# Three PSUM banks for the turned probabilities; a unit's two outputs in one bank

## What was changed

The turns use three banks in place of two (4, 5 and 7), so a turn waits for the low half of the turn three before it. Bank 7 had held the turned-back output, which moves into columns 256 to 383 of bank 6, behind the result of the values in columns 0 to 255. The values of a unit, which had waited for the copy of the unit before (`ot_done`), now wait for the scaling of its turned-back output (`on_done`); the turning back, which had waited for that scaling, no longer does.

```diff
--- before.py
+++ after.py
@@ -101,7 +101,9 @@
     WOVEN = dict(alpha=1, q=3, k=4, keys=5, scores=(3, 4), update=3, y=5)
     ALONE = dict(alpha=0, q=1, k=2, keys=3, scores=(5, 6), update=4, y=7)
 
-    B_SC, B_PT, B_AV, B_ON = (0, 2), (4, 5), 6, 7
+    B_SC, B_PT, B_AV = (0, 2), (4, 5, 7), 6
+
+    ON_AT = 2 * P
 
     B_T, B_X1 = 1, 3
     B_UP, B_ACC = (0, 2), (6, 7)
@@ -544,7 +546,7 @@
                     if n % 2 == 0 and j0 == 0 and u >= 2:
                         act.wait_ge(s["av_done"], b * UNITS + u - 1)
                     copy(probs_t[:, u % 2, HI, j0:j0 + nj, (n % 2) * P:(n % 2 + 1) * P],
-                         quad(B_PT[x % 2])[:, 0:nj, :]).then_inc(s["pt_hi"], 1)
+                         quad(B_PT[x % len(B_PT)])[:, 0:nj, :]).then_inc(s["pt_hi"], 1)
                 elif step == "values":
                     u = n
                     act.wait_ge(s["av_done"], b * UNITS + u + 1)
@@ -738,7 +740,7 @@
                     dve.wait_ge(s["pt_hi"], b * PTN + x + 1)
                     at = slice((n % 2) * P, (n % 2 + 1) * P)
                     low(probs_t[:, u % 2, LO, j0:j0 + nj, at], probs_t[:, u % 2, HI, j0:j0 + nj, at],
-                        quad(B_PT[x % 2])[:, 0:nj, :]).then_inc(s["pt_lo"], 1)
+                        quad(B_PT[x % len(B_PT)])[:, 0:nj, :]).then_inc(s["pt_lo"], 1)
                 elif step == "values":
 
                     u = n
@@ -755,7 +757,7 @@
                     dve.wait_ge(s["j_done"], b * UNITS + u + 1)
                     for sl in range(2):
                         e, i = tile_at(2 * u + sl)
-                        ins = vec.tensor_scalar(on[:, i, e * HD:(e + 1) * HD], psum[:, B_ON, sl * HD:(sl + 1) * HD],
+                        ins = vec.tensor_scalar(on[:, i, e * HD:(e + 1) * HD], psum[:, B_AV, ON_AT + sl * HD:ON_AT + (sl + 1) * HD],
                                                 rs[:, 2 * u + sl:2 * u + sl + 1], gw[:, i, e:e + 1],
                                                 ALU.mult, ALU.mult)
                     ins.then_inc(s["on_done"], 1)
@@ -972,10 +974,10 @@
                         pe.wait_ge(s["proj_lo"], b * PROJ + PROJ)
                     if j0 == 0:
                         pe.wait_ge(s["exp_done"], b * TILES + n + 1)
-                    if x >= 2:
-                        pe.wait_ge(s["pt_lo"], b * PTN + x - 1)
+                    if x >= len(B_PT):
+                        pe.wait_ge(s["pt_lo"], b * PTN + x + 1 - len(B_PT))
                     for j in range(nj):
-                        ins = nc.tensor.transpose(quad(B_PT[x % 2])[:, j, :],
+                        ins = nc.tensor.transpose(quad(B_PT[x % len(B_PT)])[:, j, :],
                                                   px[n % 2][:, (j0 + j) * P:(j0 + j + 1) * P], ident[:, :])
                     ins.then_inc(s["pt_done"], 1)
                 elif step == "values":
@@ -983,7 +985,7 @@
                     e, last_j = tile_at(2 * u + 1)
                     pe.wait_ge(s["pt_lo"], b * PTN + PT_LAST[2 * u + 1])
                     if u > 0:
-                        pe.wait_ge(s["ot_done"], b * UNITS + u)
+                        pe.wait_ge(s["on_done"], b * UNITS + u)
                     for j in range(last_j + 1):
                         lo_col = P if j == last_j else 0
                         for a in (HI, LO):
@@ -994,10 +996,8 @@
                 elif step == "back":
                     u = n
                     pe.wait_ge(s["ot_done"], b * UNITS + u + 1)
-                    if u > 0:
-                        pe.wait_ge(s["on_done"], b * UNITS + u)
                     for sl in range(2):
-                        ins = mm(psum[:, B_ON, sl * HD:(sl + 1) * HD], ot[u % 2][:, sl * P:(sl + 1) * P], twice[:, :],
+                        ins = mm(psum[:, B_AV, ON_AT + sl * HD:ON_AT + (sl + 1) * HD], ot[u % 2][:, sl * P:(sl + 1) * P], twice[:, :],
                                  start=True, stop=True)
                     ins.then_inc(s["j_done"], 1)
                 elif step == "turn_on":
```

## What the kernel has to compute

```python
for e in range(E):                      # 4 experts, head width 64
    q, k, v = x @ wq[e], x @ wk[e], x @ wv[e]
    scores = scale * (q @ k.transpose(0, 2, 1))
    scores = np.where(causal, -1e9, scores)
    a = softmax(scores)
    ye = a @ v @ wo[e]
    ...                                 # weighted by the gate, the best two of four
```

## Baseline

| | |
|---|---|
| median of 3 runs | 815.29 us (813.04 to 816.25) |
| profiled execution | 811.93 us, span 810.1 us |
| TensorE matmuls busy | 734.4 us, 91% of the span |
| VectorE busy | 502.4 us, 62% |
| ScalarE busy | 285.3 us, 35% |
| turns (L978), busy; idle before them | 54.5 us; 10.8 us |
| values (L990), busy; idle before them | 54.2 us; 5.9 us |
| granted TensorE clock, mean | 0.99 |

### Its profile

The page is one execution under the profiler, slowest core; times in us unless marked ns, Lnnn a source line. Parts: engine busy times, 40 slices in busy tenths (PEclk is TensorE's granted clock), DMA queues, the critical chain, the costliest instruction groups (busy, mean ns, idle before and its releaser), DMA issues.

```text
span 810.1 us, 18000 instructions
## 1 busy us (share of the span) xinstructions
PE 734.4 (91%) x6512; PEld 682.6 (84%) x6512; DVE 502.4 (62%) x1429; ACT 285.3 (35%) x725; POOL 95.1 (12%) x139
## 2 busy tenths in 40 slices
PE   2677898999999989999999989899999998999995
PEld 2566788999898978899898878799989987889995
DVE  3994788446665588645667478844676568854321
ACT  0113577321111477422111257622111157743110
POOL 9996000010000000000000000001000000000000
PEclk9989999999999999999999999999999999999998
DMA  9995300003544300002353410000442030000000
GB/s 182 168 179 103 75 1 1 2 18 51 83 66 65 100 2 2 1 1 54 45 99 47 96 41 1 1 2 21 66 73 40 13 88 1 1 2 1 21 20 19
DMA packets 123122, 37.48 MB, mean 46 GB/s; under 512 B 118512, under 2 KB 118752, under 8 KB 123024
## 3 DMA queue, kind: packets, MB, share of 16 engines
q1 hardware_dynamic: 116512, 25.58, 20.2%
q0 software_dynamic: 3344, 10.23, 4.1%
q10 hardware_dynamic: 3168, 0.39, 0.5%
HBM read 25.17 MB, written 4.72 MB: 37 GB/s over the span
## 4 chain that ended last, share of the span: by engine, by line
PE 70%; DVE 10%; issue 6%; SPq 6%; ACT 5%; DMA 2%; DVEq 0%; ACTq 0%; POOL 0%; POOLq 0%
PE psum L1048 19%; PE psum L1061 18%; PE psum L941 5%; PE psum L990 4%; PE psum L944 3%; PE psum L978 3%; PE psum L1021 3%; PE psum L896 2%; PE psum L880 2%; DVE x_all L615 2%; PE psum L860 2%; SPq L358 2%; DVE nm L733 2%; ACT x_all L502 2%; SPq L350 2%
## 5 line engine op out<-in xcount | busy, mean ns | idle before, releaser
L1048 PE MATMUL psum<-qk,w 128*128 128x256 f32 x1296 | 184.3, 286 | 0.0
L1061 PE MATMUL psum<-w,qk 128*128 128x384 f32 x864 | 179.6, 344 | 0.2
L1048 PEld LDWEIGHTS psum<-qk,w 128*128 128x128 f32 x1296 | 168.5, 188 | 3.3 <-issue 1.2
L1061 PEld LDWEIGHTS psum<-w,qk 128*128 128x128 f32 x864 | 145.0, 188 | 4.0 <-issue 2.9
L794 DVE SCALAR_TENSOR_TENSOR qk<-psum,qk 128x256 fp32r<-128x256 f32 x144 | 60.9, 423 | 140.7 <-ACT qk L575 138.2
L575 ACT ACTIVATE qk<-psum 128x256 fp32r<-128x256 f32 x144 | 55.2, 383 | 248.0 <-PE psum L1048 248.0
L502 ACT ACTIVATE x_all<-psum 128x512 fp32r<-128x512 f32 (+3 forms) x152 | 65.8, 455 | 99.8 <-PE psum L908 68.5
L615 DVE TENSOR_TENSOR x_all<-psum,x_all 128x512 fp32r<-128x512 f32 (+3 forms) x152 | 75.2, 508 | 20.2 <-ACT x_all L502 18.4
L615 DVE TENSOR_TENSOR qk<-psum,qk 64x384 fp32r<-64x384 f32 (+1 forms) x88 | 48.9, 556 | 37.5 <-ACT qk L502 36.3
L537 ACT ACTIVATE fs<-psum,nm 128x640 f32<-128x640 f32 (+2 forms) x96 | 60.9, 634 | 25.4 <-DVE nm L733 24.5
L978 PE MATMUL psum<-ident,fs 128*128 128x128 f32 x336 | 54.5, 279 | 10.8 <-DVE x_all L615 6.0
(11 more groups left out here) (117 smaller groups left out, 1012.0 us busy)
## 6 DMA issues: line engine op xcount, KB each, us to landing
q_swap<-qk SPq DMA_DIRECT2D x32, 192.0 KB, 3.5
ld<-in_alpha_dram SPq DMA_DIRECT2D x24, 192.0 KB, 3.2
ld<-in_q_dram SPq DMA_DIRECT2D x24, 192.0 KB, 4.0
ld<-in_k_dram SPq DMA_DIRECT2D x24, 192.0 KB, 4.6
stage<-in_moe_w_ch_dram POOLq DMA_DIRECT2D x12, 384.0 KB, 4.8
out_dram<-x_wide POOLq DMA_DIRECT2D x24, 192.0 KB, 2.2
ldv<-in_v_dram SPq DMA_DIRECT2D x22, 96.0 KB, 4.3
ldv<-in_v_dram SPq DMA_DIRECT2D x22, 64.0 KB, 3.6
```

What stands on the lines that cost most here:

```text
L1048: ins = mm(bank(B_UP[m % 2], MT), w1[:, wa, kt, f * P:(f + 1) * P], xnt[:, xa, kt, c0:c0 + MT], start=kt == 0 and wa == xa == HI, stop=kt ...
L1061: ins = mm(bank(B_ACC[t], DM), hid(m)[:, ha, t * P:(t + 1) * P], w2[:, wa, f, :], start=f == 0 and ha == wa == HI, stop=f == FT - 1 and wa ...
```

## Timing with the edit

Run time went up by 3.2%.

The change made the kernel slower: 841.14 us median of 4 runs (836.77 to 841.89) against 815.45 us for the kernel before in the same comparison, 25.7 us more. The ratio is 1.0319, 95% interval 1.0294 to 1.0343. The profiled execution after has a span of 840.0 us (before 810.1 us).

The account below looks back on a forecast made before the run. The prediction took a loop through TensorE and VectorE to bound the attention; 22 us of new waits, less 6 us for the turns and some 3 us hidden, added 13 us to 815.3: 828 us, range 817 to 838.

Parts of the forecast that it names:

- the direction: Whole kernel: slower by over 0.5%, given a chance of 85%; within 0.5% had 8%.
- The price of a unit: Attention, values behind the scaling of the unit before: delay between nothing and 1.4 us, taken as 0.5 us a unit.
- an early unit: Attention, first batch: values start at 111.37 us, scaling ends at 111.63; values would move back about 0.3 us, earlier turn or not.
- a later one: Attention: values start at 128.01 us, scaling ends at 129.40, 1.4 us later, as other VectorE work lies between.
- a delay returns in the next round: Attention loop: next scores and turn stand behind the values, VectorE waits for that turn; most of a delay returns.
- rough sum: Attention: eleven units of a batch at 0.5 us make 5.5 us, four batches 22 us of added waiting.
- the discount: Attention: 6 us for the turns and some 3 us hidden by other waits, taken off the 22 us.
- the turns' lost wait: TensorE before the turns: wait for the low half two turns before vanishes, 6.0 us over 16 turns, at most saved.
- what other waits would hide: Attention: some 3 us of the values' added delay would be hidden by other waits.
- 13 us: Whole kernel: the predicted net loss over 815.3 us, giving the forecast of 828 us.
- The way in which it might have ended faster: Attention: earlier turns let VectorE finish each scaling early; 6.0 us saved, about 810 us; faster by over 0.5% had 7%.

## Looking back

### Why the prediction had the direction right and the size wrong

- **Main cause.** One wait makes the loss. After the change the values of a unit wait until VectorE has scaled the turned-back output of the unit before. With that wait alone put into the kernel before, and nothing else, it took 840.8 us (ratio 1.035); the full change took 841.14 us (1.032). With three banks and no such wait it took 812.1 us (0.9955), in a kernel that scales the copied output in place of the turned-back one and so leaves out the turning back from its result. The prediction named this wait as the cause of a loss, and that holds.

- **Why the wait can't just be left off.** The two halves of the shared bank don't overlap in columns, so the data alone would let the values go ahead. The Trainium skill, "PSUM — Partial Sum Buffer", section "PSUM bank collisions raise a hardware error", says that two engines must not use one bank on the same partitions at the same time, even at different addresses, and advises guarding by bank. No run here tried it unguarded, so nothing here shows what the chip would do.

- **The price of a unit was right.** Read from the trace before, as the distance from the start of the values to the end of the scaling, it was 0.3 us in an early unit, 1.4 us in a later one, and between nothing and 1.2 us in the others. In the fourth batch after the change the time from one unit's values to the next grew by 0.35 us in the early unit, 1.45 us in the later one, and by 0.20 to 1.25 us in six of the others; three units lost nothing, and one of these won 0.28 us back. That a delay returns in the next round also held: TensorE's next scores and turn stand behind the values, VectorE's next maximum waits for those scores, and so the delays add up, to 4.69 us in that batch. The prediction's rough sum was 5.5 us a batch, 22 us for four; at 4.69 us four batches make 18.8 us. That the four attention stages grew by 22.9 us, so close to 22, is luck: some 4 us of that came from the clock, which was not in the sum.

- **The step that failed was the discount.** From the 22 us the prediction took off 6 us for the turns' lost wait and 3 us for what other waits would hide, and came to 13 us; the measured loss is 25.7 us. The 6 us were no saving. The turns did start earlier, and their wait of 6.0 us did vanish, but the values behind them start when the scaling ends, whenever the turns were done. The wait at the turns and the wait at the values are in series on TensorE, and both end by VectorE's work, so only the later end counts. With the wait, two banks took 840.87 us and three 841.14 us. In the fourth batch, at a granted clock of 1.00 in both, the attention took (from its first turn to the MLP's first matmul) 51.70 us with the wait alone and 51.51 us with the third bank as well: 0.2 us a batch in place of the 1.5 us taken off. Without the wait the kernel with the third bank was 3.2 us faster, part of which can be its shorter scaling (0.53 us a unit against 0.59 us). The prediction had itself said that the values would move back whether the turn came earlier or not, and then took the 6 us off all the same.

- **A second term was missing: the clock.** The 3 us for hidden delays were about right (18.8 us are some 3 us under 22). But in the first three batches the granted clock fell after pauses of up to 1.85 us ahead of the values, once to a mean of 0.58 over 3.5 us; the mean over the stage was 0.97 in each of the three. The fourth batch had a pause of 1.81 us and kept 1.00. Over all traces ten of the twelve attention stages with the new wait show a mean grant under 1.00, and none of the eight without it. The attention lost 22.9 us and not 18.8 us, so the slower clock is worth an estimated 4 us there. Another 2.6 us of the span lie in the stages between the attentions, 1.9 us of them in the first. There TensorE worked on 23 matmuls in the first 4 us, at a mean grant of 0.57, where the kernel before had 36 at 1.00, and over the stage it was busy 141.85 us in place of 140.37 us. With the wait alone that stage began in the same way (23 matmuls, 0.57) and was 2.5 us longer than before; in the two kernels in which it began at 1.00, the shared bank with two banks for the turns and the three banks without the wait, it was 0.2 and 0.8 us longer. So some 1.5 us, the growth of the busy time, go with the clock too. What the runs show in place of the 13 us is then 18.8 us of waits, between 5 and 6 us that go with the clock, and about 1 us that stays open.

- **The way in which it might have ended faster** was that earlier turns would let VectorE finish the scaling in time. They can't: VectorE runs its steps in a fixed order, and the scaling stands behind the maximum of the next scores and both low halves, whose start is set by the turn that comes first in the round. In the early unit read in both traces the scaling ended after the values could have begun, with two banks as with three. The kernel with three banks and without the wait shows it directly: in nine of the eleven units of each batch the scaling of the unit before ended after the values had started, by 0.3 to 1.3 us.

### What to carry to other kernels

Before two results are put in one PSUM bank, look in the trace for the last reader of the one and the first writer of the other: from then on they stand in one chain, and the price is the distance between them, to be read unit by unit, and it returns in every round if the loop runs through both. When a change removes one wait and adds another further down on the same engine, the two are not to be netted: what is saved ahead of the later wait is lost in it. Where a bank is short, what follows from this (not tried here) is to share it between uses whose readers are done long before, not between a result and the next one's accumulation.

### What the runs showed of the hardware that was not expected

Pauses of under 2 us were followed by a fall of TensorE's granted clock from 1.00 to the lower level for some microseconds, and not each time: after a pause of 1.85 us in the first batch the mean grant was 0.58 for 3.5 us, while in the fourth batch, after 1.81 us at the same place, it stayed at 1.00. Over all traces, the three kernels with the wait had a longest pause of 1.8 to 1.9 us in every attention stage, and ten of these twelve stages show a mean grant of 0.94 to 0.97; the two kernels without the wait had no pause there over 1.2 us, and all eight stages show 1.00. The windows of the fourth batch after the change, from that pause's end on, show it:

```profile
728.86:734.54 5.68, 4.16 (x33) 1.00 0.00 1
734.54:737.90 3.36, 2.82 (x22) 1.00 0.00 0
```

The Trainium skill, "TensorE: Matmul & The Clock Gate", section "What's actually happening", describes the slow clock as the resting state that activity lifts. The attention stage after the change agrees, as far as it was read: the falls came behind pauses (0.58 behind the one of 1.85 us), and the kernel before, whose pauses there were 1.2 us at most, kept 1.00 in all four of these stages.

The start of the kernel, before the change acts, is not the same in each execution: the first turn came at 96.5 us in the profile before and at 99.2 to 100.9 us in the four others. A difference of two spans has to be cut by stages before it is given to a change.
